# Attention and routed experts in one kernel: an earlier last v load, zeros issued ahead of w1, and four PSUM banks for the first product

**Profile.** One profiled execution on the slowest core, in us unless ns is written; L12 is line 12 of the kernel. 1 busy time (PEld: TensorE's weight loads), 2 busy tenths in 40 slices (PEclk: granted clock), 3 DMA queues, 4 the chain that ended last, 5 costly groups with the idle time before them and its releaser, 6 DMA issues.

```text
span 208.9 us, 5010 instructions
## 1 busy us (share of the span) xinstructions
PE 187.9 (90%) x1784; PEld 160.5 (77%) x1784; DVE 117.8 (56%) x255; ACT 104.6 (50%) x238; POOL 85.2 (41%) x165
## 2 busy tenths in 40 slices
PE   0599999999999979699899799999999999999960
PEld 0477778787777757488799688899988899998850
DVE  3537988898977996579846580045594015640000
ACT  2356779898776943960633661135492134431110
POOL 6447954767555575950074002154002127100112
PEclk9999999999999997999999999999999999999995
DMA  5799988999897936999999907618421013200111
GB/s 151 200 206 234 217 154 239 190 205 217 176 263 212 280 65 208 333 380 334 403 398 402 349 15 260 246 58 310 135 100 43 38 38 106 77 3 0 50 50 50
DMA packets 35061, 38.62 MB, mean 185 GB/s; under 512 B 20128, under 2 KB 23712, under 8 KB 35040
## 3 DMA queue, kind: packets, MB, share of 16 engines
q1 hardware_dynamic: 33152, 32.44, 56.1%
q0 software_dynamic: 1680, 5.51, 7.2%
q10 hardware_dynamic: 208, 0.39, 0.6%
HBM read 29.68 MB, written 8.65 MB: 183 GB/s over the span
## 4 chain that ended last, share of the span: by engine, by line
PE 71%; DMA 10%; POOL 7%; issue 5%; SPq 3%; DVE 3%; POOLq 1%; ACT 1%
PE y_ps L1431 24%; PE h_ps L1397 18%; PE out_ps L1217 5%; PE score_ps L1187 5%; DMA qn<-in_q 4%; PE prob_ps L1201 4%; DMA vn<-in_v 4%; PE score_ps L1176 3%; PE turn_ps L1157 2%; PE turn_ps L1224 2%; POOL xg L166 2%; PE turn_ps L1164 2%; PE x_ps L1289 2%; DMA out<-y,scatter_idx 1%; PE turn_ps L1170 1%
## 5 line engine op out<-in xcount | busy, mean ns | idle before, releaser
L718 POOL DMA_INDIRECT out<-y,scatter_idx x9 | 9.1, 1007 | 66.4 <-ACT y L877 66.4
L1035 DVE SCALAR_TENSOR_TENSOR h_lo<-h_ps,h_hi 128x384 fp32r<-128x384 f32 x24 | 13.2, 554 | 39.5 <-ACT h_hi L868 39.5
L1397 PE MATMUL h_ps<-x_hi,w_hi 128*128 128x384 f32 x96 | 30.7, 340 | 0.9 <-DVE h_lo L1035 0.8
L1397 PE MATMUL h_ps<-x_lo,w_hi 128*128 128x384 f32 x96 | 30.2, 335 | 0.0
L1397 PE MATMUL h_ps<-x_hi,w_lo 128*128 128x384 f32 x96 | 30.1, 336 | 0.0
L1431 PE MATMUL y_ps<-w_hi,h_hi 128*128 128x512 f32 x72 | 28.2, 391 | 0.0
L1431 PE MATMUL y_ps<-w_hi,h_lo 128*128 128x512 f32 x72 | 28.1, 390 | 0.0
L1431 PE MATMUL y_ps<-w_lo,h_hi 128*128 128x512 f32 x72 | 28.1, 390 | 0.0
L781 ACT ACTIVATE prob<-score_ps,nmax 128x118 f32<-128x118 f32 x96 | 25.5, 362 | 3.5 <-DVE nmax L933 3.5
L868 ACT ACTIVATE h_hi<-h_ps 128x384 fp32r<-128x384 f32 x24 | 11.8, 492 | 30.7 <-PE h_ps L1397 30.7
L877 ACT ACTIVATE y<-y_ps,gate_now 128x512 f32<-128x512 f32 x9 | 6.2, 690 | 35.5 <-PE y_ps L1431 35.5
(11 more groups left out here) (188 smaller groups left out, 347.7 us busy)
## 6 DMA issues: line engine op xcount, KB each, us to landing
w_raw<-in_moe_w SPq DMA_DIRECT2D x24, 512.0 KB, 7.7
qn<-in_q SPq DMA_DIRECT2D x8, 384.0 KB, 5.7
vn<-in_v SPq DMA_DIRECT2D x8, 384.0 KB, 5.4
out<-zeros SPq DMA_DIRECT2D x1, 3072.0 KB, 16.1
vwin<-in_v SPq DMA_DIRECT2D x16, 176.0 KB
kn<-in_k SPq DMA_DIRECT2D x7, 384.0 KB, 4.1
x_rows<-x_tok SPq DMA_DIRECT2D x1, 1536.0 KB, 7.2
vwin<-in_v SPq DMA_DIRECT2D x16, 82.5 KB
```

The source lines that it names most:

```text
L1035: dve.scalar_tensor_tensor(out=h_lo[:, g, :], in0=h_ps[g % 2][:, 0:CAP], scalar=0.0, in1=h_hi[:, g, :].bitcast(F32), op0=ALU.max, op1=ALU. ...
L1397: done = pe.matmul(h_ps[g % 2][:, 0:CAP], a[:, c, g * P:(g + 1) * P], b[:, c, :], start=first and at == 0, stop=last and at == len(order) - 1)
```

**Starting point.**

| what | value |
|---|---|
| time, median of 3 runs | 211.34 us (211.29 to 211.77) |
| the profiled execution | 210.61 us, span 208.9 us |
| TensorE (PE) busy | 187.9 us, 90% |
| VectorE (DVE) busy | 117.8 us, 56% |
| ScalarE (ACT) busy | 104.6 us, 50% |
| GpSimd (POOL) busy | 85.2 us, 41% |
| chain that ended last | PE 71%, DMA 10%, POOL 7%, issue 5% |
| granted TensorE clock | 0.981 of full speed |
| the DMA of the zeros | 3072 KB, 16.1 us from issue to landing |
| a DMA of a part of w1 or w2 | 512 KB, 7.7 us in the median |

**Computes.**

```python
# attention: local window of +-15 keys, plus 24 block summaries (max of k, mean of v)
scores_all = concat([where(mask_l, scale * q @ k.T, -1e9), scale * q @ k_sum.T + log(32)])
a = softmax(scores_all)
x = (a @ concat([v, v_sum])).transpose(0, 2, 1, 3).reshape(1536, 512)   # B=2 H=8 S=768 D=64
# routing: one expert of 8 for each token, capacity 384 for each expert
expert = argmax(x @ w_gate); gate = softmax(x @ w_gate)[expert]
# expert: two products, F = 1024
h = relu(x_of_expert @ w1[e]); y = h @ w2[e]
out[token] = gate * y            # tokens that no expert keeps stay zero
```

**Patch.** SyncE issues the last load of v behind the last load of q, ahead of the v windows of the pair before and of the store of the first batch's x; the DMA of the zeros goes from behind w2 to behind the last windows, ahead of w1. TensorE makes the block sums of v directly behind the next step's scores. The first expert's first product uses four banks instead of two: the parts that don't need the low half of w1 are done for four groups first, both halves of the token table among them, and the low-w1 parts behind them. VectorE chooses the second batch's experts before it splits the third part of w1, and splits the fourth part, takes the first low halves of h and computes the gates only behind the slot list.

```diff
@@ -235,6 +235,7 @@
             h_ps = [ps(f"h_ps{i}", [P, 512]) for i in range(2)]
             y_ps = [ps(f"y_ps{i}", [P, 512]) for i in range(3)]
             early_ps = [h_ps[1], x_ps[2], y_ps[0]]
+            early_h_ps = [x_ps[0], x_ps[1], h_ps[0], h_ps[1]]
 
 
             q_loaded = [sem(f"q_loaded{i}") for i in range(2)]
@@ -421,6 +422,9 @@
                     load_v(sp, p - 1)
                     sp.wait_ge(q_turned, 2 * p - 2)
                     load_q(sp, p)
+                    if p == PAIRS - 1:
+                        sp.wait_ge(v_folded, 3 * p - 5)
+                        load_v(sp, p)
                     if p >= 3:
                         sp.wait_ge(pv_done, 2 * p - 4)
                     load_windows(sp, p - 1)
@@ -429,10 +433,10 @@
                         sp.dma_start(rows[:, 0:TB, :], x_tok[0][:]).then_inc(early_x_stored, 16)
                     if p == 2:
                         sp.dma_start(wg[:, :, 0:E], w_gate.rearrange("(c p) e -> p c e", p=P)).then_inc(wg_loaded, 16)
-                sp.wait_ge(v_folded, 3 * PAIRS - 8)
-                load_v(sp, PAIRS - 1)
                 sp.wait_ge(pv_done, STEPS - 4)
                 load_windows(sp, PAIRS - 1)
+                sp.dma_start(out.rearrange("(p z) d -> p z d", p=P), zeros[:].unsqueeze(1).to_broadcast([P, N // P, DM])
+                             ).then_inc(out_zeroed, 16)
 
                 sp.wait_ge(first_ready, 1)
                 e = first_of(sp)
@@ -447,8 +451,6 @@
                     sp.dma_start(rows[:, tiles, DM - P:DM], x_tok[1][:, mine, DM - P:DM]).then_inc(x_stored, 16)
                 for c in range(W2_PARTS):
                     load_w2(sp, e, c)
-                sp.dma_start(out.rearrange("(p z) d -> p z d", p=P), zeros[:].unsqueeze(1).to_broadcast([P, N // P, DM])
-                             ).then_inc(out_zeroed, 16)
                 sp.wait_ge(x_stored, 16 * X_STORES)
 
 
@@ -863,9 +865,10 @@
                 exps_of_logits(1)
 
                 def up(i, again):
+                    banks = h_ps if again else early_h_ps
                     for g in range(FC):
                         act.wait_ge(h_done, i * FC + g + 1)
-                        act.activation(h_hi[:, g, :], h_ps[g % 2][:, 0:CAP], ACT.Relu).then_inc(h_hi_done, 1)
+                        act.activation(h_hi[:, g, :], banks[g % len(banks)][:, 0:CAP], ACT.Relu).then_inc(h_hi_done, 1)
                         if g % 2 == 0:
                             split_w2(i, g // 2, again)
 
@@ -1030,15 +1033,15 @@
                                           x_hi[:, :, j * P:(j + 1) * P].bitcast(F32), ALU.subtract
                                           ).then_inc(x_split, 1)
 
-                def h_low(i, g):
+                def h_low(i, g, banks):
                     dve.wait_ge(h_hi_done, i * FC + g + 1)
-                    dve.scalar_tensor_tensor(out=h_lo[:, g, :], in0=h_ps[g % 2][:, 0:CAP], scalar=0.0,
+                    dve.scalar_tensor_tensor(out=h_lo[:, g, :], in0=banks[g % len(banks)][:, 0:CAP], scalar=0.0,
                                              in1=h_hi[:, g, :].bitcast(F32), op0=ALU.max, op1=ALU.subtract
                                              ).then_inc(h_split, 1)
 
                 def up(i):
                     for g in range(FC):
-                        h_low(i, g)
+                        h_low(i, g, h_ps)
                         if g % 2 == 0:
                             split_w2(i, g // 2)
                 copy_first_q()
@@ -1097,11 +1100,9 @@
                 dve.wait_ge(x_turned, LAST + 1)
                 dve.tensor_copy(x_t[1][:, DC - 1, UNIT_T + P:S], score_ps[1][:, 0:2 * P]).then_inc(x_rest_copied, 1)
                 split_x(0, early_ps, [2])
-                split_w1(0, [2])
                 dve.wait_ge(lg_done, 2)
                 choose(1, lg_of(prob_ps[1]))
-                gates()
-                split_w1(0, [3])
+                split_w1(0, [2])
 
                 dve.wait_ge(queue_done, 2)
                 queue = queue_in(prob_ps[1][:, P:])
@@ -1112,7 +1113,6 @@
                 steps_done[0] += 1
                 dve.wait_ge(position_ready, 2)
                 hots(range(TB, NT))
-                h_low(0, 0)
 
                 dve.wait_ge(chain, steps_done[0])
                 link(dve.tensor_tensor_scan(rank[:], one_row[:], used[:], 0.0, ALU.mult, ALU.add))
@@ -1127,10 +1127,14 @@
                 dve.wait_ge(token_table_done, 1)
                 slots_of(out_ps, slot_token, slots_ready)
 
+                split_w1(0, [3])
+                h_low(0, 0, early_h_ps)
+                h_low(0, 1, early_h_ps)
+                gates()
                 dve.wait_ge(x_stored, 16 * X_STORES)
                 split_w2(0, 0)
-                for g in range(1, FC):
-                    h_low(0, g)
+                for g in range(2, FC):
+                    h_low(0, g, early_h_ps)
                     if g % 2 == 0:
                         split_w2(0, g // 2)
                     if g == GATE_GROUP:
@@ -1320,6 +1324,13 @@
                             pe.wait_ge(q_copied, 4 * after + 2)
                             pe.wait_ge(kwin_built, 3 * after + 3)
                         scores(G + 1)
+                    if half == 1 and pair + 1 < PAIRS:
+                        if pair + 2 < PAIRS:
+                            pe.wait_ge(even_k_copied, 2 * pair + 6)
+                            pe.wait_ge(odd_k_copied, 2 * pair + 6)
+                        else:
+                            pe.wait_ge(q_copied, 4 * PAIRS - 2)
+                        sum_v(pair + 1)
                     if G >= 2:
                         pe.wait_ge(normed, G - 1)
                         if half == 1 and pair + 2 < PAIRS:
@@ -1330,13 +1341,6 @@
                         elif G >= 3:
                             pe.wait_ge(x_copied, G - 2)
                         turn_x(G - 2, in_row(turn_ps[0]))
-                    if half == 1 and pair + 1 < PAIRS:
-                        if pair + 2 < PAIRS:
-                            pe.wait_ge(even_k_copied, 2 * pair + 6)
-                            pe.wait_ge(odd_k_copied, 2 * pair + 6)
-                        else:
-                            pe.wait_ge(q_copied, 4 * PAIRS - 2)
-                        sum_v(pair + 1)
                     if G == 13:
                         pe.wait_ge(normed, G)
                         token_table(out_ps, range(0, TB), TB).then_inc(early_table_done, 1)
@@ -1390,11 +1394,11 @@
                         queue_of(prob_ps[0], 0)
 
 
-                def up_part(g, order, first, last):
+                def up_part(bank, g, order, first, last):
                     products = ((w1_hi, x_hi), (w1_lo, x_hi), (w1_hi, x_lo))
                     for at, (k, c) in enumerate(order):
                         a, b = products[k]
-                        done = pe.matmul(h_ps[g % 2][:, 0:CAP], a[:, c, g * P:(g + 1) * P], b[:, c, :],
+                        done = pe.matmul(bank[:, 0:CAP], a[:, c, g * P:(g + 1) * P], b[:, c, :],
                                          start=first and at == 0, stop=last and at == len(order) - 1)
                     if last:
                         done.then_inc(h_done, 1)
@@ -1409,14 +1413,14 @@
                             pe.wait_ge(x_hi_done, i * CJ + CJ)
                             for c in range(DC):
                                 pe.wait_ge(w1_hi_done, i * DC + c + 1)
-                                up_part(g, HI[c:c + 1], c == 0, False)
+                                up_part(h_ps[g % 2], g, HI[c:c + 1], c == 0, False)
                             for c in range(DC):
                                 pe.wait_ge(w1_split, i * DC - DC // 2 + c + 1)
-                                up_part(g, W_LO[c:c + 1], False, False)
+                                up_part(h_ps[g % 2], g, W_LO[c:c + 1], False, False)
                             pe.wait_ge(x_split, i * CJ + CJ)
-                            up_part(g, X_LO, False, True)
+                            up_part(h_ps[g % 2], g, X_LO, False, True)
                         else:
-                            up_part(g, ALL_PARTS, True, True)
+                            up_part(h_ps[g % 2], g, ALL_PARTS, True, True)
 
                 def down(i):
                     for j in range(CJ):
@@ -1462,23 +1466,29 @@
 
                 pe.wait_ge(x_hi_done, CJ)
                 pe.wait_ge(w1_hi_done, DC)
-                up_part(0, HI, True, False)
+                up_part(early_h_ps[0], 0, HI, True, False)
                 pe.wait_ge(x_split, CJ)
-                up_part(0, X_LO, False, False)
+                up_part(early_h_ps[0], 0, X_LO, False, False)
                 queue_of(prob_ps[1][:, P:], 1)
-                up_part(1, HI + X_LO, True, False)
+                up_part(early_h_ps[1], 1, HI + X_LO, True, False)
                 token_table(out_ps, range(0, TB), NT)
+                up_part(early_h_ps[2], 2, HI + X_LO, True, False)
```

(19 more changed lines are left out.)

**Estimate beforehand.** With TensorE 90% busy, only the moment it leaves the first expert's first product, 116.75 us, could move. Minus 1.9 us and plus 1.9 to 2.2 us gave about plus 0.2 us: 211.5 us, range 209.5 to 212.7.

**Effect.** Slower: a run takes 3.5% more time than it did.

The changed kernel takes 218.82 us (median of 4 runs, 218.53 to 220.22) against 211.56 us (211.29 to 212.14): a ratio of 1.0353, 95% interval 1.0301 to 1.0404. It is slower by 7.3 us, far above the range of the prediction. The profiled execution took 219.09 us, with a span of 217.4 us, 8.5 us over the span before.

A forecast was written before the change was run, and what follows sets the result against it.

The forecast's parts named there:

- The gain: On the chain ahead of the end of the first expert's first product: earlier v and reordering together, minus 1.9 us.
- The earlier v: At GpSimd's fold: the last v load comes 2.60 us sooner, but only some 0.25 us reaches the last values.
- The reordering before the first product: On the way to the slot list: two VectorE pieces and the first low half taken off, slots about 1.6 us sooner.
- the landing of w1: In SyncE's queue behind the zeros: the last part of w1 lands near 91.5 us; a further 1 us late, 212.6 us.
- w1 and the gather: DMA behind the zeros: rated by the 2.9 MB they moved in 8.6 us up to 88.95 us in the old kernel.
- the lateness: At ScalarE, which splits w1 before x and the logits: late w1 adds 1.9 to 2.2 us on the same chain.
- the 2.2 us: At ScalarE: with w1 landing near 91.5 us, its split before x and the logits comes about 2.2 us later.
- the direction: Of the whole kernel's time: chances 0.35 faster, 0.30 the same, 0.35 slower.

**Why the prediction was wrong.**

**The cause.** The 3 MB of zeros, put ahead of the first expert's w1 in SyncE's one DMA queue, made w1 land at 96.4 us instead of 88.95. With the zeros alone moved in the old kernel, the time rose to 218.01 us (ratio 1.0318, interval 1.0148 to 1.0489); with the zeros alone put back in the changed kernel, it fell to 209.94 us, 0.9% below the old one (interval 0.5 to 1.3%). All other parts of the change together are a gain.

**The gain came in the forecast size, partly by luck.** The earlier v was said to give only 0.25 us at the gather, since the gather waits for VectorE's slot table: 0.37 us came. The reordering before the first product was said to give 1.6 us at the slot list (the table from which the next experts' rows are gathered), 1.9 us together with the v: with the zeros put back, the stretch from the first high part of x to the second expert's turning (TensorE's transposes of its rows, with which it begins) took 24.98 us instead of 26.46, a gain of 1.5 us, and the time fell by 0.9%, or 1.9 us. But in that trace the high part of x itself came 1.91 us later than in the old kernel (92.20, not 90.29), though TensorE's last attention step began 0.73 us sooner: TensorE's clock was at its lower level from 84.04 to 90.87 us, around a wait of 2.85 us for GpSimd's rows of v. The old kernel waited 2.07 us there and had its lower stretch earlier, for 3.4 us from 77.93. The prediction had no such term.

**The step that failed is the landing of w1, forecast for about 91.5 us.** It came at 96.4 us, 4.9 us late, and the packet records divide that in two.
- 3.0 us come from the zeros. I let them end at 83.7 us, at 400 GB/s; their packets ran from 76.93 to 86.73 us. They started about 1.1 us later than that implies (83.7 less 7.9 us for 3.15 MB), as SyncE issued them at 75.66 us and not at 74.4, and they took 9.8 us for 3.15 MB, or 321 GB/s, in part because the rate fell to between 129 and 206 GB/s from about 84.4 to 86.0 us while the engines stayed busy.
- 1.9 us come from w1 itself. I gave w1 and the gather 7.8 us behind the zeros; it landed 9.7 us behind them. The gather's packets began at 86.5 us, with w1's. In the last 2.4 us of w1 there are 18 packets, mostly one after the other at 0.16 us each, which suggests that one of the DMA engines was behind the rest. The zeros need not be the reason: from its first packet to its last w1 took 9.8 us here, 9.6 us with the zeros put back, 8.4 us in the old kernel, and 7.5 to 9.5 us in the other runs.

That w1 has to queue was right: its first packet started at 86.05 us, when the zeros had 0.7 us to go. The Trainium skill (DMA: Bandwidth & Descriptors, section "Queues, rings and completion order") states that one issuing engine's DMAs share a ring on each DMA engine and are consumed in ring order there; the trace agrees with the number just given.

**The term that was missing is TensorE's clock.** I took the lateness to cost its own length. ScalarE, in order, held the high part of x and the logits behind w1's third and fourth part; TensorE stood idle for 3.67 us, and its granted clock then was at half, 1.2 GHz instead of 2.4, for 6.8 us. The last logits took 2.71 us instead of 1.50, the first eight products 3.11 us instead of 1.83. With TensorE kept busy over that wait by 30 products whose result is not read, the clock stayed up, the slot list came 2.67 us sooner apart from a w1 that landed 0.89 us sooner, and the ratio fell from 1.0353 to 1.0186. The Trainium skill (TensorE: Matmul & The Clock Gate, Part 1) tells of the same two levels, the lower one behind idleness; the trace agrees, with the idle 3.67 us and the lower level behind them.

**The accounting.** Against the run with the zeros put back, the high part of x came 5.18 us later (97.38, not 92.20), and from there to the slot list it took another 2.95 us longer, nearly all of it the clock. That is 8.13 us at the slot list and 8.07 us at the second expert. Half of the zeros in the same place cost almost nothing (210.0 us, ratio 0.9931): the landing was 3.8 us sooner than with all of them, near 92.6 us, TensorE's wait for the logits was 0.99 us, and the clock stayed up behind it. With the zeros put back ScalarE waits for TensorE anyway, so there a landing up to about 91.1 us would have been free. So the loss is not in proportion to the bytes: it starts where the slack ends, and then the clock adds to it. By that trace the 2.2 us that I put on a landing at 91.5 us were too much.

**ScalarE's order is part of it.** With w1's last two parts split behind x and the logits, zeros still ahead, the logits were copied 4.06 us sooner and the time was 215.9 us. The rest stayed: w1's second part still stood ahead of x and came only at 91.98 us, and the clock was low there from 93.3 to 103.5 us.

The range was too narrow for what I knew: the direction hung on one landing time, worked out from the rate of the busiest slices of the old trace, and I gave it an error of 1 us.

**What to carry to other kernels.**

A bulk store that nobody waits for soon belongs behind every load that somebody does wait for in the same queue; an idle stretch of the DMA engines that is shorter than the store is no free place for it (here some 3.5 us at 0 to 3 GB/s in the old trace, for a store of 9.8 us). Before moving a transfer ahead of a load, find the load's slack (here over 2 us in the trace with the zeros put back: it had landed by 88.8 and was needed by 91.1) and price the delay with the rate that the transfer has among its neighbours, not with the rate of the busiest slices; let the load's own time vary by as much as it does from trace to trace (here 7.5 to 9.8 us). Where the delay makes TensorE idle, add the slower products behind the wait.

**What the runs showed of the hardware that I had not expected.**

The zeros' rate fell to between 129 and 206 GB/s for 1.6 us with busy engines, a little after GpSimd had issued its gather (79.9 to 83.8 us). Their packets of 2 KB, which had taken some 85 to 89 ns, took 154 to 222 ns there (medians of half-microsecond stretches). The kernel before shows a similar dip (115 to 295 GB/s near 83 us). What makes it was not tried.

VectorE's six one-hot rows of the first batch took half the time once the last fold no longer ran beside them. The old kernel's line, and the changed kernel's:

```profile
73.46 3.13 DVE L1007 TENSOR_SCALAR hot<-slots,position 128x384 bf16<-128x384 int16 x6
```

```profile
74.83 1.46 DVE L1010 TENSOR_SCALAR hot<-slots,position 128x384 bf16<-128x384 int16 x6
```

In the old kernel GpSimd folds v from 73.37 to 76.2 us, right beside them; in the changed one the fold ends at 74.70, ahead of them. The old kernel's six rows of the second batch, with no fold beside them, took 1.47 us. The Trainium skill (SBUF — State Buffer, section "SBUF: two separate sides") states that VectorE and GpSimd share a pair of ports that one of them holds at a time; the two lines fit that, but no run here isolates it. These 1.7 us made up for steps that ran about 1.3 us later, after TensorE had waited 1.12 us in step 3 for folded v with the sum placed ahead of the turning of x; that this wait made all of the 1.3 us is not shown.
